# Expert units with sorted rows and operands turned by DMA and VectorE in place of TensorE transposes

**Profile.** How to read it: one execution, slowest core, us unless ns; L and a number is a source line. 1 busy time by engine, 2 the same in 40 slices (tenths; PEclk the granted TensorE clock), 3 DMA queues, 4 the chain that set the end, 5 groups by cost and what they waited for, 6 DMA issues and landing times.

```text
span 1438.9 us, 29461 instructions
## 1 busy us (share of the span) xinstructions
PE 1404.4 (98%) x9239; PEld 1207.8 (84%) x9240; DVE 760.8 (53%) x1876; ACT 488.7 (34%) x1032; POOL 127.3 (9%) x143
## 2 busy tenths in 40 slices
PE   6899999999999999999999999999999999999997
PEld 6788888888888888888888898878888888888885
DVE  4587566676666676666676756652141134344411
ACT  4432233323332323232323221442252244354422
POOL 2000000000000000000000000121111111111111
PEclk9999999999999999999999999999999999999999
DMA  7433233214433213234211113432141124344410
GB/s 227 118 95 100 79 96 82 67 46 100 79 93 85 67 46 100 79 89 89 66 47 45 46 44 61 169 114 87 44 149 50 44 89 150 102 155 157 159 43 33
DMA packets 172330, 129.10 MB, mean 90 GB/s; under 512 B 95098, under 2 KB 135690, under 8 KB 172236
## 3 DMA queue, kind: packets, MB, share of 16 engines
q1 hardware_dynamic: 163676, 105.43, 27.1%
q0 software_dynamic: 7872, 21.09, 4.5%
q10 hardware_dynamic: 688, 1.33, 0.2%
HBM read 100.59 MB, written 28.51 MB: 90 GB/s over the span
## 4 chain that ended last, share of the span: by engine, by line
PE 92%; DMA 3%; DVE 1%; ACT 1%; issue 1%; SPq 1%; POOL 0%; POOLq 0%; ACTq 0%; DVEq 0%
PE psAcc L1497 27%; PE psH L1485 26%; PE psAcc L1627 15%; PE psH L1606 15%; PE psOY L1616 2%; PE psOY L1431 1%; PE psQ L1587 1%; PE psOY L1393 1%; DMA AR<-rows,uid 1%; DMA uid<-lists 1%; DMA AR<-in_q_dram 1%; PE psOY L1452 1%; DMA lists<-meta,slot 0%; PE psQ L1462 0%; SPq L431 0%
## 5 line engine op out<-in xcount | busy, mean ns | idle before, releaser
L1485 PE MATMUL psH<-XG,W 128*128 128x384 f32 x2304 | 422.0, 337 | 12.3 <-DVE W L1089 8.3
L1497 PE MATMUL psAcc<-W,XG 128*128 128x512 f32 x1728 | 424.8, 396 | 0.0
L1485 PEld LDWEIGHTS psH<-XG,W 128*128 128x128 f32 x2304 | 405.3, 189 | 21.8 <-issue 12.9
L1497 PEld LDWEIGHTS psAcc<-W,XG 128*128 128x128 f32 x1728 | 318.5, 188 | 71.8 <-DVE XG L1125 6.9
L786 ACT ACTIVATE XG<-AR 128x128 fp32r<-128x128 f32 (+1 forms) x384 | 129.5, 363 | 486.6 <-DVE AR L1121 435.7
L1606 PE MATMUL psH<-W,XG 128*128 (+1 forms) x996 | 250.3, 400 | 0.0
L1627 PE MATMUL psAcc<-W,XG 128*128 (+1 forms) x984 | 241.8, 394 | 0.0
L1118 DVE TENSOR_SCALAR AR<-psH,acol 128x384 f32<-128x384 f32 x192 | 117.4, 612 | 183.6 <-PE psH L1485 182.0
L1627 PEld LDWEIGHTS psAcc<-W,XG 128*128 128x128 f32 x984 | 181.7, 188 | 36.8
L1606 PEld LDWEIGHTS psH<-W,XG 128*128 128x128 f32 x996 | 180.9, 188 | 36.6
L1297 DVE TENSOR_TENSOR XG<-psOY,XG 128x512 fp32r<-128x512 f32 x82 | 56.6, 690 | 217.1 <-ACT XG L844 217.1
(11 more groups left out here) (205 smaller groups left out, 750.1 us busy)
## 6 DMA issues: line engine op xcount, KB each, us to landing
AR<-in_moe_w_dram SPq DMA_DIRECT2D x68, 512.0 KB, 4.6
AR<-in_k_dram SPq DMA_DIRECT2D x16, 576.0 KB, 4.3
rows<-AR SPq DMA_DIRECT2D x36, 256.0 KB, 2.1
AR<-rows SPq DMA_DIRECT2D x132, 64.0 KB, 2.0
AR<-in_v_dram SPq DMA_DIRECT2D x14, 576.0 KB, 5.9
xr<-AR SPq DMA_DIRECT2D x30, 256.0 KB, 5.8
AR<-xr SPq DMA_DIRECT2D x120, 64.0 KB, 2.0
AR<-in_q_dram SPq DMA_DIRECT2D x112, 48.0 KB, 2.2
```

What stands on the lines that cost most here:

```text
L1485: mm = pe.matmul(psH[f % 2][:, 0:TILE], w_in_v[:, wp, cc, f * P:(f + 1) * P], xT[:, b, xp, cc, :], start=(cc == 0 and (wp, xp) == PARTS[0] ...
L1497: mm = pe.matmul(psAcc[m][:, :], gT[:, (FC * t + f) % 3, gp, m * P:(m + 1) * P], w_out_v[:, wp, f, :], start=(f == 0 and (gp, wp) == PARTS ...
```

**Timings so far.**

| what | value |
|---|---|
| profiled execution, its span | 1440.69 us, 1438.9 us |
| granted TensorE clock over the span | 0.996 |
| busy PE, DVE, ACT, POOL | 1404.4, 760.8, 488.7, 127.3 us |
| matmuls of the dense pair, L1485 and L1497 | 422.0 and 424.8 us busy |
| matmuls of the experts, L1606 and L1627 | 250.3 and 241.8 us busy |
| low part of a turned block, DVE L1297 | 690 ns each, x82 |
| high part of a turned block, ACT L844 | 595 ns each, x82 |
| low part of a piece of expert weights, DVE L1097 | 1219 ns each, x64 |
| DMA | 129.10 MB, mean 90 GB/s |

**Task.**

```python
kv = einsum('bhsd,bhse->bhde', k, v)            # q, k, v: 8 batches, 8 heads, 576, 64
out = einsum('bhsd,bhde->bhse', q, kv)
x = out / sqrt(mean(out * out, -1) + 1e-6) * g_norm          # then laid out as (4608, 512)
h = x @ w_in                                    # (512, 2048)
x = (maximum(h, 0) + alpha * minimum(h, 0)) @ w_out          # (2048, 512)
e_idx = argmax(x @ w_gate, axis=1)              # 8 experts
gate_w = softmax(x @ w_gate)[e_idx]; eom = sigmoid(x @ w_output_gate)
for e in range(8):
    mask = e_idx == e
    out[mask] = gate_w[mask] * eom[mask, e] * (maximum(x[mask] @ w1[e], 0) @ w2[e])   # 512 -> 1024 -> 512
```

**Change tried.** Where the last evacuation of a tile is done, its rows are stored with the columns in another order (in bands of 32). After routing, the rows themselves and their gate weight and id are scattered into the order of the experts in DRAM, for which each tile's rows are fetched once more. A unit then loads 128 consecutive sorted rows in four block transfers, and VectorE transposes their 32x32 blocks, from SBUF into PSUM, which makes the x of the unit turned as a whole. h is stored to DRAM, fetched in the same way, and turned in two VectorE instructions. The twelve TensorE transposes of a unit are gone. TensorE now runs both h blocks of unit v+2 and then both y blocks of unit v. The last unit of an expert starts earlier in its rows in place of being padded, and the number of units is not changed. The later expert weights are loaded from GpSimd's queue. Tile 0 runs its dense steps one at a time, each followed by the output step before it, in place of in pairs. The waits and layouts that go with this are left out of the diff below.

```diff
-    rows = nc.dram_tensor("rows", (N + 1, DM + META), F32).ap()
-    lists = nc.dram_tensor("lists", (SLOTS, 1), I32).ap()
+    rows = nc.dram_tensor("rows", (N, DM), F32).ap()
+    sorted_x = nc.dram_tensor("sorted_x", (SLOTS, DM), F32).ap()
+    sorted_m = nc.dram_tensor("sorted_m", (SLOTS, 2), F32).ap()
+    hs = nc.dram_tensor("hs", (4 * P, F2), F32).ap()
...
-        uxT = XG[:, 0:2 * DM].rearrange("p (h c n) -> p h c n", h=2, c=CH)
-        uhT = XG[:, 2 * DM:2 * DM + 2 * F2].rearrange("p (h c n) -> p h c n", h=2, c=FE)
+        uxT = XG[:, 0:4 * DM].rearrange("p (s h c n) -> p s h c n", s=2, h=2, c=CH)
+        uhT = XG[:, XN:XN + 2 * F2].rearrange("p (h c n) -> p h c n", h=2, c=FE)
...
+        def in_bands(x, c):
+
+            return x.rearrange("p (r c i) -> p c r i", r=4, c=c)
...
+            with engine.Fori(1, (UNITS - 3) // 2) as w:
+                for k in range(2):
+                    with engine.If(2 * w + 1 + k < done):
+                        unit(2 * w + 1 + k, 1 - k, w + k, w + 1)
 
...
+            def fetch_y_again(t):
+                sp.wait_ge(lg_mm, TG * (t + 1))
+                sp.dma_start(y_sb, rows[TILE * t:TILE * (t + 1), :].rearrange("(m p) n -> p m n", p=P)
+                             ).then_inc(y_again, 16)
...
+            def load_x(u, r, past):
+                if not (isinstance(past, int) and past < 1):
+                    sp.wait_ge(ux_turned, past)
+                at = offset(u)
+                for quad in range(4):
+                    sp.dma_start(xq[32 * quad:32 * quad + 32, r, :, :],
+                                 sorted_x[bass.ds(at, P), P * quad:P * quad + P].rearrange("(a j) n -> j a n", j=32)
+                                 ).then_inc(x_in[r], 16)
...
+            def store_h(u, slot4, past):
+                sp.wait_ge(uh_set, 2 * u + 2)
+                if not (isinstance(u, int) and u < 4):
+                    sp.wait_ge(h_back, 64 * past)
+                sp.dma_start(hs[P * slot4:P * slot4 + P, :], h_sb).then_inc(h_saved, 16)
+
+            def fetch_h(u, slot4):
+                sp.wait_ge(h_saved, 16 * u + 16)
+                if not (isinstance(u, int) and u == 0):
+                    sp.wait_ge(uh_turned, 2 * u)
+                for quad in range(4):
+                    sp.dma_start(hq[32 * quad:32 * quad + 32, :, :],
+                                 hs[P * slot4:P * slot4 + P, 2 * P * quad:2 * P * quad + 2 * P].rearrange(
+                                     "(a j) n -> j a n", j=32)).then_inc(h_back, 16)
...
-                load_ids(u + 2, r)
-
-            next_ids(0, 0, 0)
-            next_ids(1, 1, 0)
-            load_expert(early_expert(SECOND), 0, 8)
-            store_meta(TILES - 1)
+            load_expert(sp, early_expert(sp, STAR), 0, 0)
+            sp.wait_ge(x_sorted, 16 * TG * (TILES - 1))
+            sp.wait_ge(m_sorted, 16 * TG * (TILES - 1))
+            load_x(0, 0, -1)
+            load_x(1, 1, 0)
+            load_meta(0, 0, 0)
+            load_meta(1, 1, 0)
+            load_expert(sp, early_expert(sp, STAR), 1, 4)
+            load_x(2, 0, 1)
+            store_h(0, 0, -1)
+            load_x(3, 1, 2)
+            sp.wait_ge(lg_mm, TG * TILES)
+            fetch_h(0, 0)
+            store_h(1, 1, 0)
+            fetch_h(1, 1)
...
+            def unit(v, r, n, m):
+                load_x(v + 4, r, v + 3)
+                load_meta(v, r, n)
+                store_h(v + 2, r, v + 1)
+                fetch_h(v + 2, r)
...
+            def sort_rows(t):
+
                 pool.wait_ge(slot_set, t + 1)
+                if t < TILES - 1:
+                    pool.wait_ge(y_again, 16 * t + 16)
+                else:
+                    pool.wait_ge(y_set, 3 * t + 6)
+                    pool.wait_ge(x_in[0], 64 * 2)
+                    pool.wait_ge(x_in[1], 64 * 2)
                 pool.sem_inc(pool_passed, 1)
                 for m in range(TG):
-                    pool.indirect_dma_start(lists, bass.IndirectOffsetOnAxis(ap=slot[:, m:m + 1], axis=0),
-                                            meta[:, m, 1:2].bitcast(I32), None).then_inc(listed[m], 16)
+                    pool.indirect_dma_start(sorted_x, bass.IndirectOffsetOnAxis(ap=slot[:, m:m + 1], axis=0),
+                                            y_sb[:, m, :], None).then_inc(x_sorted, 16)
+                pool.wait_ge(meta_set, 2 * t + 2)
+                pool.sem_inc(pool_passed, 1)
                 for m in range(TG):
-                    pool.wait_ge(listed[m], 16 * t + 16)
-                    pool.sem_inc(pool_passed, 1)
+                    pool.indirect_dma_start(sorted_m, bass.IndirectOffsetOnAxis(ap=slot[:, m:m + 1], axis=0),
+                                            meta[:, m, 0:2], None).then_inc(m_sorted, 16)
+                pool.wait_ge(x_sorted, 16 * TG * (t + 1))
+                pool.wait_ge(m_sorted, 16 * TG * (t + 1))
+                pool.sem_inc(pool_passed, 1)
...
-
-            def unit(u, r, n, ahead=True):
-                if ahead:
-
-                    pool.wait_ge(ux_tr, u + 1)
-                    pool.wait_ge(umeta_set, u + 1)
-                    gather(r, n + 1)
-                scatter(u, r, n)
-
...
-            gather(0, 0)
-            gather(1, 0)
-            unit(0, 0, 0)
-            pool.wait_ge(ids_in[1], 32)
-            put_in_lists(TILES - 1)
-            unit(1, 1, 0)
-
-            pool.wait_ge(y_saved, 16 * TG * TILES)
-            pool.wait_ge(meta_saved, 16 * TILES)
-            unit(2, 0, 1)
-            unit(3, 1, 1)
+                sort_rows(t)
+            pool.wait_ge(early_set, 4)
+            load_expert(pool, early_expert(pool, SECOND), 0, 8)
...
+                    act.wait_ge(x_sorted, 16 * TG * t)
+                nc.scalar.activation(in_bands(y_sb[:, m, :], CH), psAcc[m][:, :].rearrange("p (c r i) -> p c r i", c=CH, r=4),
+                                     ACT.Copy).then_inc(y_set, 1)
...
+            def ux_high(u, r, past):
+                act.wait_ge(ux_turned, u + 1)
+                if not (isinstance(past, int) and past < 1):
+                    act.wait_ge(uh_mm, 2 * past)
+                nc.scalar.activation(uxT[:, r, 0, :, :], x_turned_u, ACT.Copy).then_inc(ux_hi, 1)
 
             def uh(u, half):
-                act.wait_ge(uh_mm, 2 * u + half + 2)
-                act.wait_ge(ut_mm, 2 * u + half + 1)
-                nc.scalar.activation(h_sb[:, half, :], psH[half][:, :], ACT.Relu).then_inc(uh_set, 1)
-
-            def ut(u, half):
-                act.wait_ge(ut_mm, 2 * u + half + 3)
-                act.wait_ge(uy_mm, u + 1)
-                nc.scalar.activation(uhT[:, 0, 4 * half:4 * half + 4, :],
-                                     psO[:, :].rearrange("p (c n) -> p c n", c=4), ACT.Copy).then_inc(ut_hi, 1)
-
-            def uy(u, r, n):
-                act.wait_ge(uy_mm, u + 2)
+                act.wait_ge(uh_mm, 2 * u + half + 1)
+                if not (isinstance(u, int) and u == 0):
+                    act.wait_ge(h_saved, 16 * u)
...
+            def uh_high(u, half, past):
+                act.wait_ge(uh_turned, 2 * u + half + 1)
+                if not (isinstance(past, int) and past < 0):
+                    act.wait_ge(uy_mm, 2 * past + 1 + half)
+                nc.scalar.activation(uhT[:, 0, 4 * half:4 * half + 4, :], h_turned[half], ACT.Copy).then_inc(uh_hi, 1)
...
+            def unit(v, r, n, m):
+                u = v + 2
+                ux_high(v + 3, 1 - r, v + 2)
+                uh(u, 0)
                 uh(u, 1)
-                ux(u + 1)
-                expert_high(u, 0)
-                ut(u, 1)
-                expert_high(u, 1)
-                expert_high(u, 2)
-                uh(u + 1, 0)
-                expert_high(u, 3)
-                uy(u, u - 2, 1)
-
...
+            def x_turn_u(u, r, n):
+                dve.wait_ge(x_in[r], 64 * n + 64)
+                if not (isinstance(u, int) and u == 0):
+                    dve.wait_ge(ux_lo, u)
+                V.transpose(out=x_turned_u.rearrange("p c (a j) -> p c a j", j=32),
+                            in_=xq[:, r, :, :].rearrange("p a (c i) -> p c a i", c=CH)).then_inc(ux_turned, 1)
+
+            def ux_low(u, r):
+                dve.wait_ge(ux_hi, u + 1)
+                V.tensor_tensor(uxT[:, r, 1, :, :], x_turned_u, uxT[:, r, 0, :, :].bitcast(F32), ALU.subtract
+                                ).then_inc(ux_lo, 1)
+
+            def h_turn(u):
+                dve.wait_ge(h_back, 64 * u + 64)
+                if not (isinstance(u, int) and u == 0):
+                    dve.wait_ge(uh_lo, 2 * u)
+                for half in range(2):
+                    V.transpose(out=h_turned[half].rearrange("p c (a j) -> p c a j", j=32),
+                                in_=hq.rearrange("p a (c i) -> p c a i", c=FE)[:, 4 * half:4 * half + 4, :, :]
+                                ).then_inc(uh_turned, 1)
+
+            def uh_low(u, half):
```

(161 more changed lines are left out.)

518 lines of the change are left out of this document (227 added, 291 removed).

**Effect.** New time over old: 0.985, so faster.

The changed kernel took 1422.26 us (median of 4 runs, 1419.82 to 1426.49) beside 1446.57 us for the kernel before on the same chip: a ratio of 0.985, 95% interval 0.982 to 0.988. It is some 24 us faster, where 50 were forecast (1395 for 1445), and 1422 us lies above the range of 1382 to 1418 us.

The account below looks back on a forecast made before the run. The prediction took TensorE to bound the experts' steady loop. From 1445 us it took 58 for transposes and 4 for gather waits and added 12 at the junction, giving 1395 us, with a range of 1382 to 1418 us.

Parts of the forecast that it names:

- 1.42 us off each of 41 units, 58 us: Experts' stage: removing twelve TensorE transposes and the restart of weight loads behind them saves 1.42 us a unit, 58 us.
- the old waits for gathered rows: Experts' stage: the 4.0 us that TensorE waited for gathered rows should go too.
- the step that put the steady loop of the experts at no loss: Steady loop of experts: it stays bound by TensorE, with four blocks of 10.92 us a unit and no waits charged.
- the size of the junction between the last dense tile and that loop: After the last dense tile, before the second unit's y: 12 us of TensorE waits were charged.
- The DMA share in the loop: Steady loop: about 1.05 MB more a unit raises the DMA share from 0.39 to an estimated 0.74.
- the trip of h: Steady loop: h's round trip through DRAM has two pairs of blocks as slack, some 20 us, and needs about 12.
- the clock at 1.00: Experts' stage: TensorE is busy throughout at a granted clock of 1.00, so what leaves its queue leaves the end time.
- VectorE's work, some 45 us: Junction: routing, unit table, eight weight splits, transposes and low parts take VectorE some 45 us; TensorE has about 35 us of blocks.
- Some was gained that the forecast had put at zero: First tile in single steps and the added sorting traffic: together put at zero.
- The way to the other side that the forecast named: Experts' loop: DMA queues saturate, units take 12.5 us instead of 11, time 1455 us; slower was given 0.06.

**Why the prediction was wrong: the right saving, and 12 us given back where 55 were.**

The direction was right, and so was the saving. The forecast took 1.42 us off each of 41 units, 58 us, for twelve TensorE transposes. Between undisturbed blocks a unit went from 12.34 to 10.88 us. With the old waits for gathered rows and small gaps the stage of the experts could have fallen by 66.6 us, from 516.7 to 450.1. What failed is the step that put the steady loop of the experts at no loss, as bound by TensorE throughout, and, less, the size of the junction between the last dense tile and that loop: 12 us were charged as given back in all, and 55 were. (Gains of single runs below are taken from ratios to the kernel before; the changed kernel has 0.985.)

1. **The loop was charged nothing, and lost 28.1 us. This is the main cause of the missed size.** The DMA share in the loop had been estimated at 0.74, and was 0.67 at 216 GB/s between 1300 and 1380 us and 0.62 over the whole loop, so the average was about right, even high. The step that failed was to judge the transfers by their average. The weights come in bursts of 2 MB, in which the 16 engines are full (a share of 1.03 at 316 GB/s over 5.7 us), and everything else that is issued then is late: a load of 1 KB landed after up to 7.1 us in place of 1.7, the store of h after up to 7.1 in place of 2.6. With the weight pieces of the loop cut to an eighth of their bytes, and all instructions, waits and their order kept (the later experts then work with other weights), the kernel took 1397.1 us, ratio 0.970 in place of 0.985, and the loop lost 0.7 us. So the bytes of the pieces cost it, not the splits of the weights and not the amount of work on any engine. That it is their bursts and not their sum is read from where the losses lie, each at the pieces of a next expert; the same bytes spread out were not tried. The Trainium skill, on the page "DMA: Bandwidth & Descriptors", section "Queues, rings and completion order", says that a transfer's semaphore write is strongly ordered and "lands only after every earlier write from that SDMA engine, across its queues". By that rule a small load on SyncE's queue is reported as landed only behind the writes of weight pieces that came earlier to the same DMA engines from GpSimd's queue. The trace agrees, with up to 7.1 us beside full pieces and at most 2.2 us beside light ones, but no run here tells this order from the mere sharing of full engines.

2. **In-order queues turned a late small transfer into late operands.** The forecast gave the trip of h some 20 us of slack and a need of 12. It did not see a transfer with hardly any: the load of ids and gate weights, issued in the unit that uses it. ScalarE waited for it with the high parts of the next h behind, and in the place read closest a wait of 6.3 us had 3.7 us of slack. With that load one unit earlier the kernel took 1408.9 us, ratio 0.977: 12 us gained by the place of one 1 KB load a unit. With h evacuated ahead of the next x on ScalarE, so that its trip starts earlier, it took 1411.1 us, ratio 0.979. Both, with VectorE and ScalarE reordered at the junction, gave 1404.3 us, ratio 0.973, and a loop that lost 14.0 us. The other half of the loop's loss is the trip of h and x under the bursts, or what such edits don't reach; it was not separated further.

3. **The longer waits cost more than themselves.** After 2.6 us without matmuls the granted clock stood at 0.50 of full speed, the lower level of 1.2 GHz, and the pair of blocks behind took 8.47 us instead of 5.44. The forecast had the clock at 1.00 in this stage, since it had no waits in the loop. Of the 28.1 us of the loop 16.4 are waits (11.4 for low parts of h, 5.0 for the evacuation of h); some 8 more are four pairs of blocks, each behind a wait of 2.3 us or more, that ran in part at the lower clock, and the rest is short gaps.

4. **The junction was charged 12 us and lost 20.2, for the most part for another reason.** The forecast had VectorE's work, some 45 us, as its bound. That holds for the first wait of TensorE there, 3.7 us behind VectorE's routing operations, which with the slower pair of blocks after it makes some 5.5 us; it stayed at 3.7 us in every reordered junction. But then VectorE waited 8.1 us, for the x of the fifth unit, and ScalarE 15.1 us, and the table and the second unit's operands stood behind that wait; TensorE waited 6.4 and 4.1 us. This larger part is a chain: routing of the last tile, scatter of its rows, load of x, table, load of the next x, each through a queue with other things in it. Single links do not shorten it. With the sort ahead of the weight pieces on GpSimd's queue the load of x moved by 2.4 us only, and the time not at all (ratio 0.988). With the second unit's y freed from the wait it started 12.3 us earlier, but the third's waited 9.8 us, and the junction stayed at 67.7 us. With the table copied earlier too it was 64.0 us long. What the rest of the 20 us would take was not tried.

5. **Some was gained that the forecast had put at zero, and in part by luck.** The first expert block starts 4.8 us earlier, at 907.55 for 912.39. That is not the work of the first tile's single steps: TensorE waits 1.5 us for split weights there in place of 8.3, but at 161 us it is 2.1 us behind the kernel before (163.42 for 161.33 at the same matmuls). Then the kernel before has a wait of 2.7 us for which the profile names no releaser, with slower matmuls after it, and the changed kernel has none, and is 2.3 us ahead (179.32 for 181.59). 1.4 us more are a gather that TensorE no longer waits for; the last 1.1 us were not traced. In the traces of the other runs, with the same first stage, the first expert block starts between 903.1 and 906.8 us, so this term is no firmer than some 4 us. From the last matmul to the end of the span it takes 5.3 us in place of 9.8; why was not isolated. Against that the drain, from the last unit's h on, lost 6.8 us: the y of the last two units have no h of a later unit in front, so each waits (2.3 and 2.1 us) for the evacuation and the parts of the one before.

In sum, by the two profiles: 66.6 us could be saved in the stage, 55.0 were lost again in it, 4.8 came in front and 4.5 behind, which makes 20.9 us; the spans differ by 20.8. The loop is charged here with what it lost in the fastest run of the changed kernel; other traces of the same loop lost 31.1 to 38.4 us.

The way to the other side that the forecast named, saturated DMA queues with every unit at 12.5 us, was half right: the engines are full where weight pieces meet the trips of h and x. But they are so in bursts, and only those units pay.

**What to carry to other kernels.**

When work moves from TensorE to a round trip through DRAM, look at the fullest stretch of the DMA engines and not at the mean, and ask of every transfer, the smallest first, how long before its use it is issued and what stands behind its wait in the same engine's order. A load of 1 KB a unit, in the wrong place, cost 12 us here, as much as the transposes of eight units. In a software pipeline with in-order queues a wait that is taken away may only move to the next link, so follow the chain to the end of the stretch before counting a gain. And take several traces of one kernel before reading a loss of a few us from one.

**What the runs showed of the hardware.**

A load of 1 KB took 1.7 us to land in the median and 2.2 us at most beside weight pieces of 64 KB, and up to 7.1 us beside pieces of 512 KB on another engine's queue, of which four moved at a time. After a wait of 2.6 us TensorE's granted clock stood at 0.50 for 5.35 us. The length of a wait did not by itself tell how long the pair of blocks behind it, 24 matmuls, took. With the small load one unit earlier a wait of 1.9 us was followed by a pair of blocks of 7.3 us. With h evacuated first a wait of 2.2 us was followed by one of 7.3 us and a wait of 2.4 us by one of 5.75 us, hardly longer than the usual 5.60. With three edits together a wait of 5.4 us was followed by one of 7.3 us. After the same wait of 2.3 us in the drain the pair took 5.73 us in the changed kernel, and 7.34 us in the one with the table copied first. VectorE transposes a 128x512 tile block by block from SBUF into PSUM in 702 to 724 ns, about as fast as from SBUF to SBUF (703 ns).
